# Two-product tiles of a mixture-of-experts stage: the order of the first and second product on TensorE, and where the second one's results go

### What is the reference?

```python
def _moe_ref(x, w_gate, w_local, w1, w2):      # x: 2 x 768 x 512, w1: 8 x 512 x 1024, w2: 8 x 1024 x 512
    ...
    for b in range(B):
        prev_e = -1
        for s in range(S):
            fresh_e = int(np.argmax(logits[b, s]))
            ...                                # e: fresh_e, or the expert of the row before
            h = np.maximum(x[b, s] @ w1[e], 0.0)
            out[b, s] = p[e] * (h @ w2[e])
```

### What was edited?

TensorE's order becomes: `up(1)`, then for each t from 0 to 16 the first product of tile t+2 and the second product of tile t mixed: block 0 of `up(t+2)`, then block f of `up(t+2)` and block f-1 of `down(t)` in turn, and the last block of `down(t)`. The second products of the last two tiles follow unmixed. The registers with the weights' places are kept from `up(t)` to `down(t)`, so `down` loads none of its own. `down(t)` writes `pY` and `pX` in turn, so it waits for the result of tile t-2 to be read, not t-1. VectorE scales the result of tile t before it splits the first product of tile t+2.

```diff
         def y_of(t):
-            return pX if t == NT - 1 else pY
+            return (pY, pX)[t % 2]
...
-            def up(t):
-                off = tab(0, t, 0, PARTS * (RING - 1))
-                pe.wait_ge(s_ready, tab(1, t, 8, 8 * E))
+            def tabs(t):
+                return tab(0, t, 0, PARTS * (RING - 1)), tab(1, t, 8, 8 * E)
+
+            def up_rows(t, f):
+                for d in range(DC):
+                    last = up_block(places[t], t, f, d, ((1, 0), (0, 0), (0, 1)), f % (FC // 2) == d == 0, d == DC - 1)
+                if f % (FC // 2) == FC // 2 - 1:
+                    last.then_inc(s_h, 1)
+
+            def up_ready(t, ready):
+                pe.wait_ge(s_ready, ready)
                 pe.wait_ge(s_xt[t % 2], turned(t) - (16 if t % 2 == 0 else 0))
-                wait(pe, s_hlo, 2 * (t - 1))
-                for f in range(FC):
-                    for d in range(DC):
-                        last = up_block(off, t, f, d, ((1, 0), (0, 0), (0, 1)), f % (FC // 2) == d == 0, d == DC - 1)
-                    if f % (FC // 2) == FC // 2 - 1:
-                        last.then_inc(s_h, 1)
...
-            def down(t):
-                off = tab(0, t, 0, PARTS * (RING - 1))
+            def down_rows(t, f):
+                at = places[t] + ((f // (FC // 2) * 4 + 2) * CHUNK + f % (FC // 2) * DM)
+                last = product(y_of(t)[:, 0:DM], HT[:, t % 2, 0, :], HT[:, t % 2, 1, :], f, at, FC)
+                if f == FC - 1:
+                    last.then_inc(s_y, 1)
+
+            def down_ready(t):
                 pe.wait_ge(s_hlo, 2 * t + 2)
-                if t < NT - 1:
-                    wait(pe, s_yc, t)
-                for f in range(FC):
-                    at = off + ((f // (FC // 2) * 4 + 2) * CHUNK + f % (FC // 2) * DM)
-                    last = product(y_of(t)[:, 0:DM], HT[:, t % 2, 0, :], HT[:, t % 2, 1, :], f, at, FC)
-                last.then_inc(s_y, 1)
-
+                wait(pe, s_yc, t - 1)
...
+            places[1], ready = tabs(1)
+            up_ready(1, ready)
+            for f in range(FC):
+                up_rows(1, f)
             for t in range(NT - 2):
-                up(t + 1)
-                down(t)
-            up(NT - 1)
-            down(NT - 2)
-            down(NT - 1)
+                places[t + 2], ready = tabs(t + 2)
+                up_ready(t + 2, ready)
+                down_ready(t)
+                up_rows(t + 2, 0)
+                for f in range(1, FC):
+                    up_rows(t + 2, f)
+                    down_rows(t, f - 1)
+                down_rows(t, FC - 1)
+            for t in range(NT - 2, NT):
+                down_ready(t)
+                for f in range(FC):
+                    down_rows(t, f)
...
-            for t in range(NT - 2):
-                split_h(t + 1)
+            split_h(1)
+            for t in range(NT):
                 yc(t)
-            split_h(NT - 1)
-            yc(NT - 2)
-            yc(NT - 1)
+                if t + 2 < NT:
+                    split_h(t + 2)
```

More of the change, by code:

```diff
@@ L1273, in up_block @@
                 return last
-            def up(t):
-                off = tab(0, t, 0, PARTS * (RING - 1))
-                pe.wait_ge(s_ready, tab(1, t, 8, 8 * E))
-                pe.wait_ge(s_xt[t % 2], turned(t) - (16 if t % 2 == 0 else 0))
-                wait(pe, s_hlo, 2 * (t - 1))
-                for f in range(FC):
-                    for d in range(DC):
-                        last = up_block(off, t, f, d, ((1, 0), (0, 0), (0, 1)), f % (FC // 2) == d == 0, d == DC - 1)
-                    if f % (FC // 2) == FC // 2 - 1:
-                        last.then_inc(s_h, 1)
+            def tabs(t):
[7 more added lines that the diff above has]
+                pe.wait_ge(s_ready, ready)
+                pe.wait_ge(s_xt[t % 2], turned(t) - (16 if t % 2 == 0 else 0))
             def first_up():
-                off = tab(0, 0, 0, PARTS * (RING - 1))
                 pe.wait_ge(s_ready, tab(1, 0, 8, 8 * E))
@@ L1292, in first_up @@
                     for d in range(DC):
-                        up_block(off, 0, f, d, ((1, 0), (0, 0)), f % (FC // 2) == d == 0, False)
+                        up_block(places[0], 0, f, d, ((1, 0), (0, 0)), f % (FC // 2) == d == 0, False)
                 pe.wait_ge(s_xlo, 1)
@@ L1296, in first_up @@
                     for d in range(DC):
-                        last = up_block(off, 0, f, d, ((0, 1),), False, d == DC - 1)
+                        last = up_block(places[0], 0, f, d, ((0, 1),), False, d == DC - 1)
                     if f % (FC // 2) == FC // 2 - 1:
                         last.then_inc(s_h, 1)
-            def down(t):
-                off = tab(0, t, 0, PARTS * (RING - 1))
-                pe.wait_ge(s_hlo, 2 * t + 2)
-                if t < NT - 1:
-                    wait(pe, s_yc, t)
-                for f in range(FC):
-                    at = off + ((f // (FC // 2) * 4 + 2) * CHUNK + f % (FC // 2) * DM)
-                    last = product(y_of(t)[:, 0:DM], HT[:, t % 2, 0, :], HT[:, t % 2, 1, :], f, at, FC)
-                last.then_inc(s_y, 1)
+            def down_rows(t, f):
[4 more added lines that the diff above has]
+            def down_ready(t):
+                pe.wait_ge(s_hlo, 2 * t + 2)
+                wait(pe, s_yc, t - 1)
+            places = {0: tab(0, 0, 0, PARTS * (RING - 1))}
             first_xt()
```

### What does the profiler show before the change?

The page is one execution under the profiler, slowest core; times in us unless marked ns, Lnnn a source line. Parts: engine busy times, 40 slices in busy tenths (PEclk is TensorE's granted clock), DMA queues, the critical chain, the costliest instruction groups (busy, mean ns, idle before and its releaser), DMA issues.

```text
span 546.5 us, 14556 instructions
## 1 busy us (share of the span) xinstructions
PE 500.6 (92%) x5592; PEld 342.7 (63%) x5592; DVE 283.2 (52%) x466; ACT 295.3 (54%) x271; POOL 330.0 (60%) x179
## 2 busy tenths in 40 slices
PE   6989989999999999998689999998999999999994
PEld 2556766766666666776447666665666666666661
DVE  5776676766677766637573343333333343333331
ACT  2288778687788888677816208355747490000000
POOL 1248876968887797983349925965876688000001
PEclk9999999999999999999889999998999999999998
DMA  7665455554546331000944358398949573212000
GB/s 189 149 162 126 136 138 154 153 146 138 148 136 207 76 75 36 20 2 2 361 133 105 98 148 279 114 202 188 280 130 263 162 221 93 67 39 41 7 1 1
DMA packets 74001, 70.05 MB, mean 128 GB/s; under 512 B 49539, under 2 KB 58127, under 8 KB 73938
## 3 DMA queue, kind: packets, MB, share of 16 engines
q1 hardware_dynamic: 56446, 27.97, 22.0%
q10 hardware_dynamic: 14452, 33.02, 19.7%
q0 software_dynamic: 3040, 8.13, 4.6%
HBM read 47.99 MB, written 8.13 MB: 103 GB/s over the span
## 4 chain that ended last, share of the span: by engine, by line
PE 67%; DVE 12%; issue 8%; ACT 8%; POOL 2%; DMA 2%; SPq 0%; DVEq 0%; ACTq 0%; POOLq 0%
PE pO L1262 18%; PE pB L1271 12%; PE pA L1271 11%; ACT room L717 4%; PE pB L602 3%; PE pB L601 3%; DVE room L811 2%; PE pA L585 2%; PE pA L584 2%; PE pO L644 2%; PE pO L640 2%; PE pO L642 2%; DMA room<-in_k 2%; DVE room L797 2%; POOL W L379 2%
## 5 line engine op out<-in xcount | busy, mean ns | idle before, releaser
L511 POOL TENSOR_TENSOR room<-room 128x1536 f16<-128x1536 f32 x46 | 142.7, 3104 | 55.5 <-ACT room L723 55.4
L379 POOL TENSOR_TENSOR W<-room,W 128x1024 f16<-128x1024 f32 x64 | 135.3, 2132 | 46.9 <-ACT W L371 45.8
L365 ACT ACTIVATE room<-W 128x1024 f32<-128x1024 f32 x64 | 65.2, 1047 | 84.9 <-DMA W<-in_moe_w 65.5
L1262 PE MATMUL pO<-W,room 128*128 x432 | 97.8, 384 | 11.6 <-issue 11.6
L811 DVE TENSOR_REDUCE room<-pA 128x2 f32<-128x1536 f32 x46 | 80.6, 1752 | 45.1 <-PE pA L585 45.1
L717 ACT ACTIVATE room<-pB 128x1536 f32<-128x1536 f32 x48 | 69.5, 1448 | 46.9 <-PE pB L602 46.7
L1262 PEld LDWEIGHTS pO<-W,room 128*128 128x128 f16 x432 | 42.5, 99 | 61.2 <-issue 16.5
L1271 PE MATMUL pA<-room,W 128*128 128x128 f16 x960 | 74.3, 224 | 1.8 <-issue 0.9
L1271 PEld LDWEIGHTS pA<-room,W 128*128 x960 | 63.3, 97 | 14.5 <-issue 3.0
L723 ACT ACTIVATE room<-room 128x1536 f16<-128x1536 f32 x48 | 71.2, 1483 | 1.5
L1271 PE MATMUL pB<-room,W 128*128 128x128 f16 x864 | 65.8, 222 | 0.7 <-POOL W L379 0.7
(11 more groups left out here) (207 smaller groups left out, 696.6 us busy)
## 6 DMA issues: line engine op xcount, KB each, us to landing
W<-in_moe_w ACTq DMA_DIRECT2D x28, 1024.0 KB, 6.3
room<-room SPq DMA_DIRECT2D x93, 96.0 KB, 2.2
W<-in_moe_w SPq DMA_DIRECT2D x4, 1024.0 KB, 9.2
room<-in_q SPq DMA_DIRECT2D x16, 192.0 KB, 3.2
W<-in_v ACTq DMA_DIRECT2D x4, 768.0 KB, 5.5
x_rows<-XN SPq DMA_DIRECT2D x12, 256.0 KB, 3.2
room<-in_k SPq DMA_DIRECT2D x15, 192.0 KB, 3.5
room<-room SPq DMA_DIRECT2D x31, 18.0 KB
```

The costliest lines, as they stand in the source:

```text
L379: pool.tensor_tensor(parts(r)[:, 1, cols], FULL[:, place(r), cols], parts(r)[:, 0, cols], ALU.subtract).then_inc(s_ready, 1)
L511: pool.tensor_tensor(PTL[:, n % NP, :, :], E32[:, n % 2, :, :], PTH[:, n % NP, :, :], ALU.subtract).then_inc(s_lo, 1)
L1262: last = pe.matmul(o, l[:, cols], r, start=k == m == 0, stop=k == n - 1 and m == 2)
```

### How long did it take before?

| | |
|---|---|
| time, median of 3 | 545.9 us (545.54 to 546.59) |
| the profiled execution's own time | 548.33 us |
| its span in the profile | 546.5 us |
| PE busy | 500.6 us (92%) |
| PEld busy | 342.7 us (63%) |
| DVE / ACT / POOL busy | 283.2 / 295.3 / 330.0 us |
| granted TensorE clock, mean | 0.98 |

### Faster or slower?

Run time went down by 0.94%.

The changed kernel takes 540.5 us against 545.7 us before, a ratio of 0.9906 (95% interval 0.9882 to 0.993): 5 us faster where 32 us had been forecast. The gain is clear of the noise, but small. The profiled execution took 545.1 us, with a span of 543.3 us, so it is one of the longer ones.

What follows compares the result with a forecast made beforehand. TensorE was taken to bound the stage, its chain 12.98 us a tile; mixing was to make it 11.1 us, 32 us less over 17 mixed tiles: 545.9 - 32 = 514 us, range 506 to 528.

Steps and rivals of the forecast that it cites:

- the issue work of a mixed iteration: TensorE's queue, mixed blocks: about 0.88 us of issue per `up` block, 0.22 per `down` block, about balanced with 10.7 us of columns.
- The 0.4 us: Tile boundary on TensorE: what shows of the two `up` register loads that stay, 0.4 us a tile.
- the mean of 73 ns a matmul: TensorE's `up`: 96 matmuls in 7.04 us, 73 ns each, against 56 ns by columns; the difference put down to the queue.
- the columns' side: TensorE's mixed tiles: matmul columns take 10.7 us a tile, 0.67 us per block of either product.
- The gap of 0.6 us before each second product: TensorE before each `down`: 0.59 to 0.70 us is the 304 ns register load and what goes with it; that load goes.
- the weights were taken to be refilled well ahead of their tiles: Weight refill: finished well ahead of the tiles that use it, so not on the chain; no time counted for it.
- The way to a slower kernel that the prediction named: TensorE's clock, mixed tiles: denser work lowers it; at mean 0.8, 189 us becomes 236, total 561 us; slower had chance 0.03.

### Why was the prediction wrong?

| step | us |
|---|---|
| the place's register kept, second product loads none (0.9818) | -9.9 |
| two tiles ahead, with two result banks and VectorE's new order (1.0067) | +13.6 |
| the mix (0.9906) | -8.8 |
| sum | -5.1 |

**The step that failed first: the issue work of a mixed iteration.** The prediction put the queue's time at 0.88 us for a block of the first product and 0.22 us for one of the second, against 1.34 us of columns, and so forecast 11.1 us an iteration: the columns' 10.7 us, and 0.4 us for what shows of the register loads at a tile's boundary. Measured were 12.0 to 12.1 us, over 17 iterations some 16 us of the missing 27. The 0.4 us were in truth 1.5 us (12.05 less the 10.54 us of columns): at the start of each iteration TensorE waits 0.6 us, and the first 24 matmuls take 2.2 to 2.3 us instead of 1.5.

The 0.88 us came from the mean of 73 ns a matmul, although the prediction itself saw that the first part of a first product runs on a lead that the queue has won during the long matmuls. The right number stood in the trace where no long matmuls come first: tile 1's first product takes 8.6 to 8.7 us, (8.7 - 0.2) / 95 = 89 ns a matmul. With constant addresses the same 96 matmuls took 5.52 us, 56 ns each. The difference, 3.1 us, is about 64 address instructions of 46 ns (2.9 us): they add to the rest one for one. So three matmuls with their two address instructions take the queue about 265 ns, also in the second product if its matmuls cost the queue the same (an estimate from these numbers). A block of each product is five such groups, 1.33 us of queue instead of the 1.10 us forecast, against 1.32 us that a pair of blocks took in the trace; so in mid-iteration TensorE runs at its columns' rate and the queue gains nothing on it. The 40 groups of an iteration are 10.6 us of the queue, and its two register loads, 0.47 us each, bring it to 11.5 us, against 10.5 us of columns. That estimate lies 0.6 us under the 12.1 us measured, a rest that no run here settles.

That it is the address work was shown by making the addresses constant, in the mixed kernel without the refill: the iteration fell from 12.1 to 10.54 us and the kernel from 532.5 to 495.4 us, although both register loads stayed. And moving the loads into the middle of the iteration left it at about 12.1 us (530.8 against 532.5 us): here the queue had no slack and paid for a load wherever it stood.

On the columns' side the forecast held: 10.7 us was assumed and 10.54 us measured. The Trainium skill, "TensorE: Matmul & The Clock Gate", section "Back-to-back issue gap", has about 56 ns for an isolated 128-column matmul, and about 81 ns for a sustained stream of weight loads and matmuls. With constant addresses this trace shows (5.52 - 0.22) / 95 = 55.8 ns with a weight load for each matmul, so it agrees with the first figure and not with the second; here what lay above 56 ns was address work.

**The gain that needed no mix.** The gap of 0.6 us before each second product was the register load, as forecast: with nothing but the register kept, the kernel before takes 537.2 us, 10 us less, and less than the changed kernel. A tile takes 12.3 us that way. The mixed kernel without the refill takes 12.1 us a tile (532.5 us in all, 4.7 us less). The unmixed order hides its two register loads behind a whole second product, and no gap is left there; the mixed one meets them with only the lead that the six 512-column matmuls at its end gave, and a gap of 0.6 us shows.

**The step that failed second: the weights were taken to be refilled well ahead of their tiles and to lie off the chain.** It was read from the order before and carried over to the new one. Before, the refill of the last expert, 7, started at 430.2 us, and its first tile was asked for at 469.1 us, 38.9 us later. Now it starts at 437.3 us, as the second product of its place's last tile ends, and its first tile is due two iterations later, 24 us; the refill takes 28 us (6.2 us until the data is there, then the splits, GpSimd's last one ending at 465.6 us). Every second refilled expert comes too late, by 3 to 4 us over the usual 0.6 us. Those between are just in time, since the wait before them falls into their own two iterations: expert 6's refill starts at 409.0 us, its last split ends at 436.2 us, and its first tile starts at 437.8 us. Leaving the refill out took the mixed kernel from 540.5 to 532.5 us (by the ratios 9.6 us) and did nothing to the kernel before (547.0 against 547.1 us). That it is the order and not TensorE's higher speed was shown by undoing the mix alone, with two tiles ahead as before: the waits of 2.6 to 3.3 us were there all the same, and the kernel took 549.7 us.

**The clock.** The way to a slower kernel that the prediction named, a clock that falls because TensorE is denser, did not occur. With constant addresses, at its densest, TensorE had no idle time at all between 395 and 435 us, at a granted clock of 1.00. The clock fell in the changed kernel, but behind the waits (TensorE's busy time and granted clock in three stretches, the first before a wait, the second the wait, the third the iteration behind it):

```profile
397.40:408.90 11.50, 11.50 (x120) 1.00 0.48 130
408.90:412.40 3.50, 0.04 (x1) 0.88 1.06 271
412.40:425.80 13.40, 13.32 (x120) 0.78 0.86 301
```

(The columns are us, PE busy and its matmuls, granted clock, busy share of the DMA engines and GB/s.) At a mean of 0.78, part of that iteration ran at the lower level of 1.2 GHz, and it took 13.4 us instead of 12.0. Behind the other two waits the mean was 0.89 and 0.86 and the loss smaller. This is a part of the 9.6 us, not an addition to them.

### What carries over to other kernels?

Where addresses come from registers, count the queue's work as an engine of its own, from a stretch in which it has no lead (the first product after an idle gap), not from a mean behind long matmuls. If its sum per tile is as large as the columns', another order mostly moves the time about, and less work in the queue removes it: here one register load less per tile was worth 10 us, and no addresses at all 37 us. Take a change apart before crediting its main idea: here one kept register alone (537.2 us) was faster than the whole (540.5 us). And when an order asks for anything one step earlier, recompute the time from its release to its use: 39 us became 24 us against a refill of 28 us.

### What did the runs show of the hardware that had not been expected?

An address instruction of 46 ns in TensorE's queue showed in full: 96 matmuls of 128 columns, started behind a gap, took 8.6 us with 64 of them and 5.5 us with none. A register load from SBUF (0.30 us, with 0.17 us of instructions behind it) cost about 0.6 us where the queue had no lead, and two of them cost nothing behind 24 matmuls of 512 columns. And TensorE fell to its lower clock behind much less than a wait of 4 us too: in the kernel before, gaps of 0.85 and 0.77 us, at 369.7 and 371.5 us, were followed by a second product of 6.86 us instead of 5.35 us, with a mean granted clock of 0.72 from 370 to 376 us; why just there, no run here shows.
